# Attention and two feed-forward layers on one core: the queries are scaled on VectorE, ahead of their rounding

### What is the reference?

```python
scores = scale * np.matmul(q, k.transpose(0, 1, 3, 2))      # scale = 1/8
scores = np.where(causal, -1e9, scores)
a = softmax(scores); local = np.matmul(a, v)
mem_out = (phi(q) @ M_prev) / (phi(q) . z_prev + 1e-6)      # phi(x) = elu(x) + 1
x = g * mem_out + (1 - g) * local                           # g = sigmoid(beta)
x = gate * expert(x)                                        # top-1 of 8 experts, relu
h = x @ w_in; out = (h - tanh(h)) @ w_out
```

### Which lines change?

`q_scale`, which multiplied the upper 64 partitions of the raw queries by 1/8 in place on ScalarE after the rounding, is gone. A new `scale_q` multiplies all 128 partitions in place on VectorE before the rounding, for pair `n + 2` at tile 2 of pair `n`; the pairs 1 and 2 are scaled at the first and last tile of pair 0. `q_high` rounds the scaled queries with no scale of its own and waits for `q_scaled`. GpSimd's `q_rest` waits for the rounding instead of for the scaling.

```diff
             def q_rest(n):
                 p = n % 2
-                pool.wait_ge(q_scaled, n + 1)
+                pool.wait_ge(rounded, n * 2 + 2)
                 pool.wait_ge(k_split, n + 1)
...
             def q_high(n):
                 p = n % 2
-                act.wait_ge(q2_in[p], (n // 2 + 1) * 32)
-                act.activation(q_st[:, p, :, 0:S], q2_sb[:, p, :, :], ACT.Copy, scale=SCALE).then_inc(rounded, 1)
-
-            def q_scale(n):
-                p = n % 2
-                act.wait_ge(rounded, n * 2 + 2)
-                act.activation(q2_sb[D:P, p, :, :], q2_sb[D:P, p, :, :], ACT.Copy, scale=SCALE).then_inc(q_scaled, 1)
+                act.wait_ge(q_scaled, n + 1)
+                act.activation(q_st[:, p, :, 0:S], q2_sb[:, p, :, :], ACT.Copy).then_inc(rounded, 1)
...
                             q_high(n + 1)
-                        if i == 1:
-                            q_scale(n + 1)
...
+            def scale_q(n):
+                p = n % 2
+                dve.wait_ge(q2_in[p], (n // 2 + 1) * 32)
+                dve.tensor_scalar(q2_sb[:, p, :, :], q2_sb[:, p, :, :], SCALE, None, ALU.mult).then_inc(q_scaled, 1)
...
+                    if n == 0 and i == 0:
+                        scale_q(1)
+                    if i == 2 and 1 <= n < NP - 2:
+                        scale_q(n + 2)
                     if n < NP:
                         move_a(m)
+                    if n == 0 and i == QT - 1:
+                        scale_q(2)
```

### What did one profiled run look like?

The page is one execution under the profiler, slowest core; times in us unless marked ns, Lnnn a source line. Parts: engine busy times, 40 slices in busy tenths (PEclk is TensorE's granted clock), DMA queues, the critical chain, the costliest instruction groups (busy, mean ns, idle before and its releaser), DMA issues.

```text
span 985.2 us, 16863 instructions
## 1 busy us (share of the span) xinstructions
PE 959.0 (97%) x5460; PEld 805.6 (82%) x5461; DVE 653.9 (66%) x1259; ACT 515.7 (52%) x1077; POOL 447.9 (45%) x318
## 2 busy tenths in 40 slices
PE   8999999999889999999999999999999999999998
PEld 4777777776668888888888788999999999999997
DVE  5887877878546444444444467777777777777664
ACT  6999898887313311013120365555555655555653
POOL 3565675767864974036543454332322322322222
PEclk9999999999989999999999999999999999999999
DMA  9565664834856653136641210020100100200000
GB/s 220 148 166 145 167 185 116 243 134 150 289 177 228 216 203 131 37 136 213 231 194 43 64 44 1 1 65 1 33 33 1 36 30 1 65 1 1 33 1 32
DMA packets 51016, 103.73 MB, mean 105 GB/s; under 512 B 7425, under 2 KB 16641, under 8 KB 50433
## 3 DMA queue, kind: packets, MB, share of 16 engines
q1 hardware_dynamic: 35216, 58.06, 20.2%
q10 hardware_dynamic: 12816, 35.33, 10.1%
q0 software_dynamic: 2912, 9.44, 3.1%
HBM read 82.62 MB, written 20.19 MB: 104 GB/s over the span
## 4 chain that ended last, share of the span: by engine, by line
PE 86%; DVE 5%; DMA 3%; ACT 2%; issue 2%; POOL 1%; SPq 1%; ACTq 0%; DVEq 0%; POOLq 0%
PE scores L1726 6%; PE scores L1728 6%; PE scores L1727 6%; PE average L1633 4%; PE average L1635 4%; PE average L1634 4%; PE scores L1622 4%; PE scores L1624 4%; PE scores L1623 4%; PE average L1503 4%; PE average L1743 2%; PE mix L1744 2%; PE turned L1743 2%; PE average L1744 2%; PE turned L1744 2%; PE mix L1743 2%
## 5 line engine op out<-in xcount | busy, mean ns | idle before, releaser
L654 POOL TENSOR_TENSOR g_lo<-g,g_hi 128x384 fp32r<-128x384 f32 x96 | 97.9, 1020 | 274.9 <-ACT g_hi L897 274.4
L617 POOL TENSOR_TENSOR ring<-ring 128x2048 fp32r<-128x2048 f32 x28 | 128.1, 4613 | 100.0 <-ACT ring L826 76.7
L826 ACT ACTIVATE ring<-ring 128x2048 fp32r<-128x2048 f32 x28 | 52.2, 1909 | 180.0 <-PE average L1635 76.7
L887 ACT ACTIVATE sq<-scores 128x384 f32<-128x384 f32 x96 | 47.2, 491 | 164.1 <-PE scores L1728 164.1
L1726 PE MATMUL scores<-yt_hi,w_in_hi 128*128 128x384 f32 x384 | 131.1, 341 | 1.7 <-DVE yt_lo L1343 1.7
L1728 PE MATMUL scores<-yt_hi,w_in_lo 128*128 128x384 f32 x384 | 129.5, 337 | 0.0
L1727 PE MATMUL scores<-yt_lo,w_in_hi 128*128 128x384 f32 x384 | 128.8, 336 | 0.0
L1335 DVE COPY_PREDICATED ser<-big,th 128x384 f32<-128x384 int32 x96 | 119.1, 1241 | 3.3
L1330 DVE TENSOR_TENSOR ser<-ser,sq 128x384 f32<-128x384 f32 x96 | 55.9, 582 | 95.9 <-ACT ser L890 95.9
L1622 PE MATMUL scores<-ring,xt_hi 128*128 x200 | 81.3, 406 | 2.0 <-issue 1.4
L1633 PE MATMUL average<-ring,hidt_hi 128*128 x200 | 80.2, 401 | 1.0 <-DVE hidt_lo L1200 1.0
(11 more groups left out here) (300 smaller groups left out, 2468.9 us busy)
## 6 DMA issues: line engine op xcount, KB each, us to landing
ring<-in_w ACTq DMA_DIRECT2D x12, 2048.0 KB, 9.1
q_sb<-in_qt SPq DMA_DIRECT2D x46, 288.0 KB, 4.3
k_sb<-in_kt SPq DMA_DIRECT2D x32, 288.0 KB, 4.4
xin<-x_sorted SPq DMA_DIRECT2D x27, 256.0 KB, 3.0
y_sorted<-y_sb SPq DMA_DIRECT2D x25, 256.0 KB, 2.4
v_sb<-in_v SPq DMA_DIRECT2D x16, 256.0 KB, 2.8
ring<-in_w SPq DMA_DIRECT2D x8, 512.0 KB, 5.9
ring<-in_w SPq DMA_DIRECT2D x2, 2048.0 KB, 13.9
```

The source lines that it names most:

```text
L617: pool.tensor_tensor(ring[:, ring_at(k), 1, part], ring[:, ring_at(k), 1, part].bitcast(F32), ring[:, ring_at(k), 0, part].bitcast(F32), A ...
L654: pool.tensor_tensor(g_lo[:, t % GRING, :], g32[:, t % 2, :], g_hi[:, t % GRING, :].bitcast(F32), ALU.subtract).then_inc(g_lo_ok, 1)
```

### What were the times without the change?

| | |
|---|---|
| time, median of 3 runs | 984.37 us (982.52 to 988.5) |
| the profiled execution | 987.07 us, span 985.2 us |
| busy over the span: TensorE / VectorE / ScalarE / GpSimd | 959.0 / 653.9 / 515.7 / 447.9 us |
| busy from 20 to 200 us: TensorE / VectorE / ScalarE / GpSimd | 175.04 / 143.97 / 160.08 / 117.09 us of 180 |
| granted TensorE clock, 20 to 200 us | 1.00 |
| chain that ended last, whole span | PE 86%, DVE 5%, DMA 3%, ACT 2%, issue 2% |

### What did the forecast say?

The prediction took the attention stage as close to bound by TensorE, with ScalarE second. A gain of 0.3 us in 13 or 14 pairs, about 4 us, with VectorE's delay mostly caught up, gave 980.5 us, range 973 to 988.

### Did it help?

Run time went up by 0.88%.

The changed kernel takes 993.65 us (median of 5 runs, 991.32 to 993.95) against 983.2 us for the kernel before beside it (982.09 to 988.5): a ratio of 1.0088, 95% interval 1.0071 to 1.0105. It is slower by 0.9%, where the forecast was 980.5 us with a range to 988. The profiled execution took 993.65 us, with a span of 991.8 us against 985.2.

The account below looks back on a forecast made before the run.

Parts of the forecast that it names:

- ScalarE loses only its pass, about 17 us of work, and the rounding stays the same: Attention stage, ScalarE: only the 1,161 ns scaling pass, fifteen in all, leaves, about 17 us; the rounding pass keeps its size.
- Without the pass the exponentials begin sooner, and TensorE gains about 0.3 us in 13 or 14 pairs, some 4 us: Attention pairs: exponentials and copy about 1.0 us sooner, second heads' transposes about 0.3 us sooner; about 4 us in all.
- VectorE's pass takes 0.7 to 1.45 us, and most of its delay is caught up: VectorE, between maxima and copy: new 128 x 1152 pass, 0.7 to 1.45 us, mostly caught up before the last tile's maxima.
- GpSimd's low queries begin about 1 us sooner; it has slack: GpSimd in attention: the low part of the queries begins about 1 us sooner, and GpSimd has slack.
- Strongest way to the other side: the pass takes 1.45 us or more, contends with GpSimd, and costs 0.5 us a pair, for 991 us: Rival in attention: contention with GpSimd's subtractions delays VectorE's copy and next maxima 0.5 us a pair; no separate chance given.

### Why was the prediction wrong?

The main cause, outright: when VectorE's scaling pass begins after one of GpSimd's subtractions on SBUF, it stands still, and ends only about 0.6 us after GpSimd's instruction does. Alone the pass takes 0.75 us; in the changed kernel four of the fifteen took 2.30 to 3.06 us, and at the start a VectorE addition of a constant over 128 x 8 took 2.60 us. VectorE works its list in order, so its copy of the transposes waited too, and TensorE for the copy (1.72 us in one place). With the factor 1/8 moved into the exponentials and a maximum of the same 0.75 us at the place of the pass, the kernel took 984.34 us; with a multiplication by 1.0 there instead, 993.08 us, about as the change (993.65 us). That 8.7 us is the instruction's kind and not its length.

The Trainium skill, "SBUF — State Buffer", section "SBUF: two separate sides", says that VectorE and GpSimd share one pair of ports as "an exclusive lock, not a bandwidth split", taken by a VectorE instruction in a two-port mode, or by one with two SBUF inputs beside a GpSimd instruction that reads SBUF, and that the later one blocks. The traces agree on both kinds: the one-input multiplication (3.05 us instead of 0.75) and a two-input difference of 40 columns (1.80 us instead of 0.18). The maximum, with one input and half the columns in the same time, was not held (0.75 us).

Point by point:

- *ScalarE loses only its pass, about 17 us of work, and the rounding stays the same.* Right: 515.7 us busy became 498.5, and the rounding takes 1,176 ns as before (1,175).
- *Without the pass the exponentials begin sooner, and TensorE gains about 0.3 us in 13 or 14 pairs, some 4 us.* Right in kind, too large. The wait of the second heads' transposes fell from 2.4 to 0.5 us. With no scaling on any engine a plain pair fell from 12.78 to 12.59 us, 0.19 us, the six pairs that also carry routing work (the choice of experts, pairs 5 to 7 and 9 to 11) stayed as they were, attention ended 1.15 us sooner, and the time was 982.84 us, a ratio of 0.9975: 1 to 2.5 us.
- *VectorE's pass takes 0.7 to 1.45 us, and most of its delay is caught up.* This is the step that failed. Its own length was right (0.75 us), and in the pairs without routing work that length cost nothing: 12.59 us a pair with the maximum and with none. But the sum put the wait for GpSimd at nothing: in four pairs the pass took three to four times its length, and those pairs lost 0.76, 2.47, 1.00 and 2.39 us. What its own length costs is small: the kernel with the maximum took 1.5 us more than the one with none (984.34 against 982.84 us), and lost 0.70 and 0.65 us in the pairs 6 and 10, where VectorE first waits for the router's logits. The change lost 0.73 and 0.68 us there, its pass not held.
- *GpSimd's low queries begin about 1 us sooner; it has slack.* GpSimd had slack, but its start was what mattered. When ScalarE's pass no longer stood in front of the subtraction, it followed the low keys directly, into the place that the diff gives VectorE's pass. In the pairs 5, 7, 9 and 11 VectorE comes to its pass 0.2 to 1.0 us after the subtraction has begun; in plain pairs the pass comes first, takes 0.87 us, and it is GpSimd that mostly takes longer (3.02 us instead of 2.65). The trace of the kernel before already held a sign of this, which the prediction did not use: a VectorE difference of 40 columns took 1.00 us inside that subtraction, against 0.17 to 0.20 elsewhere.
- *Strongest way to the other side: the pass takes 1.45 us or more, contends with GpSimd, and costs 0.5 us a pair, for 991 us.* This came true nearly in time, but not as pictured: the pass is 0.75 us long, and there was no even delay. It was held in four pairs, VectorE was held at the start, and elsewhere the pass cost little. The range ended at 988 us and left this rival out. That the loss of 0.9% still fell within 1%, to which I gave 0.80, is luck: nothing in the sum limits it to that.

How the loss adds up at the end of attention, which came 9.98 us later than in the kernel before by the traces: 6.62 us in the four pairs where the pass was held (0.76 + 2.47 + 1.00 + 2.39), 1.41 us in the pairs 6 and 10 (0.73 + 0.68), 2.75 us at the start, less 0.80 us won in the others.

The start is less sure. In the changed kernel's trace the first scores came 0.67 us later than before, ahead of anything that the change touches, after 3.15 us of TensorE standing idle (1.52 before). The granted clock from 12 to 14 us was 0.50, its lower level of 1.2 GHz (0.88 before), and the first products took 0.41 to 0.45 us instead of 0.27 to 0.30. So the first maxima came 1.24 us later, and a small VectorE addition met GpSimd's low keys. The trace with the multiplication by 1.0 began in the same way (first scores at 11.90 us, 11.56 before, and 0.50 from 12 to 14 us). With an ordinary start, in the run that holds GpSimd's later subtractions, the scaling pass of pair 1 itself stood there for 2.02 us, and pair 0 ended 1.90 us late. With GpSimd's first subtraction held behind VectorE's first pass, and an ordinary start too, pair 0 ended 0.37 us late, the steps of the six pairs stayed, and the kernel took 990.32 us. So the standing still is worth about 1.5 us at the start, by one trace each; the rest of the 2.75 us goes with the late first scores, and that the change causes these is not shown.

Holding the later low-query subtractions behind the pass brought only 3 us (990.63 us): in two pairs the subtraction then met a two-input difference of 40 columns on VectorE, which took 1.80 us instead of 0.18, and the next pair's scores waited for the low queries, until 0.1 us after the subtraction's end. Those two pairs lost 2.4 us each.

Not settled: why the expert layer gives back 3.4 us of the delay (9.98 us at the end of attention, 6.6 us at its end).

### What carries over to other kernels?

Before moving work to VectorE, look at what GpSimd does at that moment: a one-input fp32 pass from SBUF to SBUF, or one with two SBUF inputs, can cost its own length plus the rest of GpSimd's instruction, and everything behind it on VectorE's list pays too. Not each of them does: an addition over 128 x 10 kept its 0.17 us inside a subtraction, and no run here shows what sets it apart. Look in the trace of the kernel before for a VectorE instruction of one shape with two lengths. A group's mean (1,400 ns) hides this; the minimum and maximum of the line (749 and 3,058 ns) and the timeline show it. Delaying one of the two engines can move the collision to another instruction, so check each later VectorE instruction on SBUF inside GpSimd's new interval, and what waits for GpSimd's result.

### What did the runs show of the hardware?

- The wait does not depend on the VectorE instruction being long: an addition of a constant over 128 x 8 took 2.60 us instead of 0.16 when it began 0.08 us after GpSimd's 2.65 us subtraction.
- A held pass does its work after the wait: over 128 x 1152 it ended 0.61 us after GpSimd's instruction (119.98 against 119.37 us), the 40 columns 0.06 us after it (104.92 against 104.86).
- It goes both ways: when VectorE's pass came 0.4 us ahead, GpSimd's subtraction took 3.02 us instead of 2.65.
- VectorE instructions that read PSUM ran at their usual length beside GpSimd's subtraction: the maxima over 128 x 1024 took 1.23 us at 115.16 us, as before, while the low keys were formed from 113.88 to 116.56.
- A maximum over 128 x 576 from SBUF and a multiplication over 128 x 1152 from SBUF to SBUF both take 0.75 us alone. The Trainium skill, "VectorE: DVE Perf Modes", section "Mode 2×_2P — use both read ports for one tensor", says that a one-input fp32 instruction on SBUF can use both read ports for twice the rate. The two lengths agree with it, and the second port is what the waiting multiplication seems to have needed. No run separates this from the other differences of the two: the multiplication reads and writes 1,152 columns, the maximum reads 576 and writes one.
